# Attention with a memory, fused with two feed-forward layers: four reorderings inside the loop over pairs of heads

### Which function is being tuned?

```python
scores = scale * np.matmul(q, k.transpose(0, 1, 3, 2))
scores = np.where(causal, -1000000000.0, scores)
scores = scores - scores.max(-1, keepdims=True)
a = np.exp(scores)
a /= a.sum(-1, keepdims=True) + 1e-09
local = np.matmul(a, v)
def phi(x):
    return np.where(x > 0, x, np.exp(x) - 1.0) + 1.0
q_p = phi(q)
mem_ret = np.einsum('bhsd,bhde->bhse', q_p, M_prev)
mem_norm = np.einsum('bhsd,bhd->bhs', q_p, z_prev)[..., None] + 1e-06
g = 1.0 / (1.0 + np.exp(-beta))[None, :, None, None]
attn = g * (mem_ret / mem_norm) + (1 - g) * local
x = attn.transpose(0, 2, 1, 3).reshape(B * S, H * D)
g1 = x @ moe_w_gate
x = (g1 * (1 / (1 + np.exp(-g1))) * (x @ moe_w_val)) @ moe_w_out
h = x @ moe2_w_in
out = (h * (1 / (1 + np.exp(-1.702 * h)))) @ moe2_w_out
```

### What was edited?

The memory product of pair n moves on PE from behind the transposes of groups 1 and 2 to the place ahead of the first value product; the transposes of the feature map move behind the value products of block 3, next to the transposes of group 0. On VectorE the low part of group 6 moves ahead of the last two maxima, and the low part of the feature map moves from the end of a pair's pass into the next pass, behind its first maximum. On ScalarE the copy of group 0 goes ahead of the copy of the feature map. No operation is added or left out.

```diff
@@ PE, pair @@
                 prob_transposes(n, old, 2)
-                memory_part(n)
                 tile_scores(m, par, 3)
                 if not final:
                     tr_q(m + 1, old)
+                memory_part(n)
                 value_part(n, 0, 0)
...
                 value_part(n, 1, 2)
-                tr_phi(m)
                 value_part(n, 0, 3)
                 value_part(n, 1, 3)
+                tr_phi(m)
                 prob_transposes(m, par, 0)
@@ DVE, pair @@
                 max_unit(m, par, 0)
+                if not first:
+                    lo_phi(n)
                 lo(1)
...
                     lo_k(m + 1, 1 - par)
+                lo(6)
                 max_unit(m, par, 7)
                 row_scale(m, 2, 0)
                 max_unit(m, par, 8)
                 row_scale(m, 2, 1)
-                lo(6)
...
                 lo_p(m, 0)
-                lo_phi(m)
@@ DVE, behind the last pair @@
             pair(PAIRS - 1, 1, final=True)
+            lo_phi(PAIRS - 1)
@@ ACT, pair @@
+                hi_p(m, 0)
                 hi_phi(m)
-                hi_p(m, 0)
```

### What did one profiled run look like?

How to read it: one execution, slowest core, us unless ns; L and a number is a source line. 1 busy time by engine, 2 the same in 40 slices (tenths; PEclk the granted TensorE clock), 3 DMA queues, 4 the chain that set the end, 5 groups by cost and what they waited for, 6 DMA issues and landing times.

```text
span 1057.4 us, 18762 instructions
## 1 busy us (share of the span) xinstructions
PE 1035.1 (98%) x6162; PEld 965.0 (91%) x6162; DVE 558.5 (53%) x1233; ACT 571.4 (54%) x1280; POOL 447.3 (42%) x434
## 2 busy tenths in 40 slices
PE   7999999998899999999999999999999999999998
PEld 5888888887899999999999999999999988888886
DVE  6888888888985444444553434346223342222221
ACT  5888888897655344443633334376555743223331
POOL 7777878897665043250623302073431840000000
PEclk9999999999999999999999999999999999999999
DMA  6322232220112312215153432134444454344442
GB/s 172 71 55 54 65 69 53 53 46 23 48 63 93 115 58 100 93 61 197 67 155 96 131 91 90 44 120 140 165 159 156 161 189 133 103 126 127 126 127 66
DMA packets 128051, 107.33 MB, mean 102 GB/s; under 512 B 66672, under 2 KB 121968, under 8 KB 127856
## 3 DMA queue, kind: packets, MB, share of 16 engines
q1 hardware_dynamic: 124336, 101.49, 31.6%
q10 hardware_dynamic: 3648, 4.98, 1.4%
HBM read 68.69 MB, written 37.75 MB: 101 GB/s over the span
## 4 chain that ended last, share of the span: by engine, by line
PE 87%; DVE 6%; issue 3%; POOL 1%; ACT 1%; DVEq 0%; DMA 0%; SPq 0%; POOLq 0%; ACTq 0%
PE psum L568 27%; PE psum L570 26%; PE psum L569 26%; PE psum L631 3%; PE psum L603 3%; DVE pT_l L939 2%; PE psum L544 2%; DVE xop L1029 1%; DVE prob L948 1%; POOL prob L1556 0%; DVE negmax L948 0%; DVE rowsum L959 0%; POOL phi_s L1524 0%; DMA beta_b<-in_beta_dram 0%; DVEq L945 0%
## 5 line engine op out<-in xcount | busy, mean ns | idle before, releaser
L568 PE MATMUL psum<-xop,wop 128*128 128x384 f32 x840 | 281.1, 335 | 4.7 <-ACT u L1350 2.9
L570 PE MATMUL psum<-xop,wop 128*128 128x384 f32 x840 | 280.6, 334 | 0.0
L569 PE MATMUL psum<-xop,wop 128*128 128x384 f32 x840 | 280.6, 334 | 0.0
L1035 DVE TENSOR_TENSOR hh<-hs,hh 128x384 fp32r<-128x384 f32 x168 | 111.6, 673 | 200.1 <-ACT hh L1344 199.8
L1344 ACT CAST hh<-hs 128x384 fp32r<-128x384 f32 x168 | 86.1, 513 | 211.8 <-PE psum L570 200.5
L568 PEld LDWEIGHTS psum<-xop,wop 128*128 128x128 f32 x840 | 157.7, 188 | 6.3 <-issue 6.3
L569 PEld LDWEIGHTS psum<-xop,wop 128*128 128x128 f32 x840 | 157.7, 188 | 0.0
L570 PEld LDWEIGHTS psum<-xop,wop 128*128 128x128 f32 x840 | 157.7, 188 | 0.0
L1580 POOL TENSOR_TENSOR wop<-wst,wop 128x512 fp32r<-128x512 f32 x60 | 80.5, 1362 | 89.4 <-ACT wop L1244 89.3
L568 PE MATMUL psum<-wo,hh 128*128 128x512 f32 x288 | 112.1, 389 | 0.0
L570 PE MATMUL psum<-wo,hh 128*128 128x512 f32 x288 | 112.1, 389 | 0.0
(11 more groups left out here) (156 smaller groups left out, 2052.0 us busy)
## 6 DMA issues: line engine op xcount, KB each, us to landing
hid<-v_ring SPq DMA_DIRECT2D x168, 192.0 KB, 1.9
hs<-hid SPq DMA_DIRECT2D x168, 192.0 KB, 2.4
wst<-in_moe_w_in_dram SPq DMA_DIRECT2D x10, 512.0 KB, 4.6
out_dram<-yo ACTq DMA_DIRECT2D x18, 256.0 KB, 3.1
q_in<-in_q_dram SPq DMA_DIRECT2D x32, 128.0 KB, 2.4
v_in<-in_v_dram SPq DMA_DIRECT2D x32, 128.0 KB, 2.2
wo_raw<-in_moe_w_out_dram SPq DMA_DIRECT2D x16, 256.0 KB, 3.4
k_in<-in_k_dram SPq DMA_DIRECT2D x30, 128.0 KB, 2.4
```

The source lines that it names most:

```text
L568: nc.tensor.matmul(dst, ah, bh, start=start, stop=False, skip_group_check=True)
L569: nc.tensor.matmul(dst, ah, bl, start=False, stop=False, skip_group_check=True)
L570: return nc.tensor.matmul(dst, al, bh, start=False, stop=stop, skip_group_check=True)
L1035: nc.vector.tensor_tensor(hh[:, slot, 1], hs[:, slot], hh[:, slot, 0], ALU.subtract).then_inc(hh_lo, 1)
```

### What were the times without the change?

| what | value |
|---|---|
| median of 3 runs | 1061.1 us (1059.22 to 1061.32) |
| profiled execution | 1059.22 us, span 1057.4 us |
| granted TensorE clock, mean | 0.999 |
| PE busy | 1035.1 us (98%) |
| PE weight loads busy | 965.0 us (91%) |
| DVE busy | 558.5 us (53%) |
| ACT busy | 571.4 us (54%) |
| POOL busy | 447.3 us (42%) |
| chain that ended last | PE 87%, DVE 6%, issue 3%, POOL 1%, ACT 1% |

### What did the forecast say?

PE was taken to work almost without pause, losing time only at late low parts from DVE. Small gains against a new stall summed to 0 to 0.2 us a pass, likeliest 0.1: 1.5 on 1061.1, giving 1062.6 us, from 1057 to 1066.

### Faster or slower?

New time over old: 1.0037, so close to no change.

The changed kernel takes 1063.73 us (median of 7 runs, 1063.48 to 1065.31) against 1060.19 us for the kernel before on the same chip; the ratio is 1.0037 with a 95% interval of 1.0025 to 1.0048, or 2.7 to 5.1 us more. The prediction said 1062.6 us. That looks closer than it was: it stood for 1.5 us on top of 1061.1 us, and the change cost 3.5 us on top of 1060.19 us.

A forecast was written before the change was run, and what follows sets the result against it.

The forecast's parts named there:

- the forecast's sum: Over 15 passes of the pair loop: 0 to 0.2 us lost a pass, likeliest 0.1, or 1.5 us in all.
- The sign: Whole kernel: slower, 1062.6 us on 1061.1; chances 0.27 faster, 0.36 same, 0.37 slower.
- stand 0.2 us for the first maximum: At the score product where the memory product leaves: PE waits from 132.16 until about 132.36 for the maximum sharing its bank.
- a switch between kinds of matmul: At that same score product: the new stall of 0.2 us replaces a switch worth about 0.1 us.
- The earlier low part of group 6: At value block 3: low part done 0.57 us earlier, yet PE stalls 0.19 us against 0.21, gaining nearly nothing.
- ScalarE's and GpSimd's work, 0.4 to 0.6 us later: Behind the two later maxima: ACT's and POOL's work is pushed back 0.4 to 0.6 us, using up slack.
- The other side: About 1056 us if the 0.61 us row-sum were freed: groups 5 and 6 earlier, PE losing about 0.35 us less a pass.

### Why the forecast had the right sign and too small a size

The main cause is the wait for the first maximum. The change took the memory product away from behind the transposes of groups 1 and 2, so PE comes to the four-block score product 0.97 us earlier; that product writes where the first maximum still reads, and in each pass PE now stands 0.42 us there. With the memory product and the low part of the feature map moved alone, a pass took 15.46 us against 15.22 before; with the first maximum made 0.29 us later in the changed kernel the gap grew to 0.69 us and the pass by 0.27; and with GpSimd's work shortened in the changed kernel the pass stayed at 15.44 us. The whole change costs 0.22 us a pass (15.44 against 15.22), just above the 0 to 0.2 us of the forecast's sum. The sign was forecast with little weight: 0.37 for slower against 0.36 for the same.

Point by point:

- *The prediction let PE stand 0.2 us for the first maximum, and took off 0.1 us for a switch between kinds of matmul that goes away there.* This mechanism was right and its size was off: the stall was 0.42 us. The sum let each engine go on 0.06 us after the modelled end of the work that it waited for, which is the gap between a low part and PE. In the changed kernel the maximum started 0.19 us after the scores ended, and PE went on 0.15 us after the maximum ended: 0.34 us for two hand-offs in place of 0.12, and both gaps stood in the trace of the kernel before. The memory product, switch included, takes 0.88 us in its new place and took 0.97 in the old one, so that the gap less the switch gives about 0.33 us; one switch fewer ahead of the first value product gives back 0.08 us (the six matmuls of that product take 0.80 us in place of 0.88), and the rest lies within 0.03 us. That is the 0.22 us a pass, where 0.1 was forecast; over the 13 passes compared it makes 2.6 us, and the last pass with the attention behind it adds 1.1 us, for which the forecast had one pass more at 0.1 us.
- *The earlier low part of group 6 gains nearly nothing at value block 3.* Right: the stall ahead of that block is 0.21 us in both kernels. The low part of group 6 does come earlier, but the transposes of the feature map that hid part of the wait for it had moved behind the product. With these transposes put back, this stall went away; yet passes still took 15.41 us, because PE then waited at the first value product instead.
- *ScalarE's and GpSimd's work, 0.4 to 0.6 us later, uses up slack* (and stood in the sum with nothing). This was a second cause and not only lost slack. The two later maxima hold GpSimd's chain back by 0.5 us, at the end of which stands the low part of v that the first value product needs. In the changed kernel the wait for the maximum, which comes first, covers it. With the other moves alone (transposes of the feature map, low part of group 6, ScalarE's two copies), where nothing covers it, a pass took 15.42 us and the kernel 1063.29 us; with 0.46 us of GpSimd's work moved to VectorE as well, 15.23 us and 1059.88 us, the time of the kernel before. So these moves lose 0.20 us a pass when made alone, the memory product and the low part of the feature map 0.24 us, and both together 0.22 us; undoing either half alone brings little or nothing back.
- *The other side, a time of 1056 us if a row-sum operation of 0.61 us on VectorE were freed by the shift.* It did not come: the operation takes 0.61 us in both kernels. The last section shows what it ends with.

What stays open in part is the 1.1 us from the start of the last pass on. The wait for the first maximum stands there once more and, with 0.23 us for the low part of v, puts PE 0.53 us back by the end of the first value product; another 0.44 us is a wait for the copy of the attention's result, which stands in the trace of every kernel with the later last maxima and in neither of the two without them. These waits are read from the traces and were not tried by themselves.

### What carries over to other kernels?

Work that seems only to stand in the way on the busiest engine may be what covers another engine's latency: before moving it, look at what the next instruction will wait for, and count both hand-offs, each with the gap that the trace shows for the same pair of operations. Here a matmul followed 0.06 us behind a subtraction on VectorE but 0.15 us behind a maximum, and a maximum 0.19 us behind a matmul. Two waits that end at nearly the same place hide each other, so that the losses of two parts do not add up and undoing one shows nothing; make each part alone, then take away both waits. Delaying small operations on an engine that is idle for about half of the time matters when a chain over other engines hangs on them.

### What did the runs show of the hardware?

A tiny VectorE operation that reads two tensors from SBUF can last until the end of the GpSimd instruction that runs beside it. In the kernel before VectorE's row-sum operation, two elements a partition, starts at 125.08, takes 0.61 us and ends at 125.69; GpSimd's row scaling over the same moment:
```profile
124.99 0.70 POOL L1556 TENSOR_SCALAR prob<-prob,rowscale 128x512 f32<-128x512 f32 x1
```
It too ends at 125.69. In the kernel before this happens 14 times between 40 and 250 us, and each time the two ends lie within 0.01 us of each other. In the last passes GpSimd also works on weights; VectorE and then GpSimd, close to the end, in the kernel where only the memory product and the low part of the feature map were moved:
```profile
245.88 1.06 DVE L906 SCALAR_TENSOR_TENSOR norm<-norm,inv_pair 128x10 f32<-128x10 f32 x1
```
```profile
245.64 1.28 POOL L1582 TENSOR_TENSOR wop<-s1w,wop 128x512 fp32r<-128x512 f32 x1
```
An operation on ten elements a partition takes 1.06 us, ends with GpSimd's (246.94 and 246.92), and the next maximum runs behind it; PE waited 1.37 us for that maximum. It takes 0.20 us in the same pass of the kernel before, 0.34 in the changed kernel and 1.14 in the changed kernel with GpSimd's shorter chain, and in each of them it ends within 0.03 us of a GpSimd instruction on weights: here it is where in GpSimd's instruction it falls that decides. The Trainium skill states the rule (SBUF — State Buffer, section SBUF: two separate sides): a VectorE operation with two SBUF inputs and a GpSimd instruction that reads SBUF take one shared pair of ports as an exclusive lock, held for the whole instruction, and the later one blocks. The trace agrees only in part. The ends that fall together fit it, but in the same kernel a row sum on three elements runs through in 0.16 us while GpSimd clips q:
```profile
123.35 0.16 DVE L959 SCALAR_TENSOR_TENSOR rowsum<-rowsum,inv_unit 128x3 f32<-128x3 f32 x1
```
```profile
122.14 1.81 POOL L1517 TENSOR_SCALAR phi<-q_in 128x640 f32<-128x640 f32 x1
```
This comes back in every pass, as does a row sum that starts 0.03 us behind a row scaling and is not held. By the measurement such an operation can be held, and what decides whether it is stays open.

After that wait of 1.37 us the granted clock of TensorE fell from 1.00 to a mean of 0.56 between 249 and 256 us, near its lower level of 1.2 GHz; this execution took 1067.75 us. With GpSimd's shorter chain in the changed kernel, PE had a wait of nearly the same length there, and the clock stayed at 1.00.
